# The second layer's weight sums at steps 14 to 50, their transfers asked by GpSimd

### Which function is being tuned?

```python
def reference(q, k, v, moe_w_gate, ..., moe2_w_a, moe2_w_b, moe2_w_out):
    # 4 batches, 8 heads, 576 positions, head dimension 64; each position sees itself and the 63 before it
    x = softmax(q @ k.T / 8, mask=(0 <= rel) & (rel < 64)) @ v      # as (2304 tokens, 512)
    x = (sigmoid(x @ w_gate) * (x @ w_val)) @ w_out                  # 512 -> 1536 -> 512
    return ((x @ w_a) * (x @ w_b)) @ w2_out                          # 512 -> 1536 -> 512
```

### What does the change do?

The steps that carry a weight unit are 14 to 50 (every second one but 24) in place of 2 to 46 (every second one but the multiples of 8). The raw loads and the stores of the units leave the sync queue and stand in GpSimd's program, in its loop over the ring of first-layer weights; there the first two units are loaded at its turns 11 and 12, where the sync queue asked them before its loop. The arithmetic and the bytes are the same.

```diff
-PREP_STEPS = [s for s in range(2, 4 * STEPS, 2) if s % 8 != 0]
+PREP_STEPS = [s for s in range(STEPS + 2, 4 * STEPS + 4, 2) if s != 2 * STEPS]
...
+            def load_weights(t):
+
+                r = p_raw[:, t % 2, :, :]
+                if t >= 2:
+                    pool.wait_ge(p_hi, t - 1)
+                    pool.wait_ge(p_lo, t - 1)
+                for at, i, j in ((0, 0, 0), (3, 0, 1), (7, 1, 0), (6, 1, 1)):
+                    pool.dma_start(r[:, at, :].rearrange("p (t n) -> p t n", t=2),
+                                 prep_block(t, i, j).rearrange("(t p) n -> p t n", p=P)).then_inc(p_in[t % 2], 16)
+
+            def store_weights(t):
+
+                pool.wait_ge(p_hi, t + 1)
+                pool.wait_ge(p_lo, t + 1)
+                pool.dma_start(wprep[t // 2, :, t % 2, :, :],
+                             p_out[:, t % 2, :, :].bitcast(F32)).then_inc(p_stored[t % 2], 16)
...
             for s in range(W_SLOTS, CHUNKS * STEPS):
                 w_ring(s // STEPS, s % STEPS)
+                if s in (STEPS - 1, STEPS):
+                    load_weights(s - STEPS + 1)
                 if prep_at(s - W_SLOTS) is not None:
                     weight_sums(prep_at(s - W_SLOTS))
+                t = prep_at(s - W_SLOTS - 2)
+                if t is not None:
+                    store_weights(t)
+                    if t + 2 < PREP_UNITS:
+                        load_weights(t + 2)
...
@@ the sync queue @@
-            load_weights(0)
-            load_weights(1)
             for s in range(CHUNKS * STEPS):
...
-                t = prep_at(s - 1)
-                if t is not None:
-                    store_weights(t)
-                    if t + 2 < PREP_UNITS:
-                        load_weights(t + 2)
```

More of the change, by code:

```diff
@@ L567, in store_x2 @@
                              staged[:, :, 0:w]).then_inc(stored, 16)
[L569 to L584, removed]
             def load_xr(s):
```

### Where does the old version spend its time?

The page is one execution under the profiler, slowest core; times in us unless marked ns, Lnnn a source line. Parts: engine busy times, 40 slices in busy tenths (PEclk is TensorE's granted clock), DMA queues, the critical chain, the costliest instruction groups (busy, mean ns, idle before and its releaser), DMA issues.

```text
span 969.5 us, 17002 instructions
## 1 busy us (share of the span) xinstructions
PE 921.8 (95%) x6089; PEld 852.0 (88%) x6089; DVE 653.9 (67%) x1332; ACT 473.2 (49%) x968; POOL 188.7 (19%) x270
## 2 busy tenths in 40 slices
PE   8997986799969999899999999999999999999998
PEld 7997875588758788688899999999999999999998
DVE  7677875467757875865667747585766857664757
ACT  7866655456546665653334434424335425243332
POOL 4332332133332322434523100000000000000000
PEclk9998997799999999999999999999999999999999
DMA  9997768947698973884685287766796677767663
GB/s 214 260 258 252 214 195 210 257 139 228 196 248 188 317 243 89 267 294 144 220 338 176 71 296 280 269 230 241 255 384 249 228 256 272 282 247 265 249 243 130
DMA packets 185442, 227.68 MB, mean 235 GB/s; under 512 B 112144, under 2 KB 140048, under 8 KB 183056
## 3 DMA queue, kind: packets, MB, share of 16 engines
q1 hardware_dynamic: 164960, 173.97, 55.8%
q0 software_dynamic: 15200, 50.34, 16.0%
q10 hardware_dynamic: 5200, 2.30, 1.0%
HBM read 178.78 MB, written 42.47 MB: 228 GB/s over the span
## 4 chain that ended last, share of the span: by engine, by line
PE 81%; SPq 9%; issue 4%; DVE 2%; ACT 2%; DMA 1%; ACTq 1%; POOL 0%; DVEq 0%; POOLq 0%
PE ps L916 14%; PE ps L914 14%; PE ps L915 14%; PE ps L771 12%; PE ps L772 12%; PE ps L773 12%; SPq L524 4%; SPq L548 2%; PE ps L766 2%; PE ps L720 1%; SPq L556 1%; SPq L576 1%; DMA blocks_t<-blocked 1%; ACT p_out L1075 1%; ACTq L556 1%
## 5 line engine op out<-in xcount | busy, mean ns | idle before, releaser
L771 PE MATMUL ps<-x_hi,gv_hi 128*128 128x512 f32 (+2 forms) x488 | 179.2, 367 | 1.9 <-issue 1.4
L773 PE MATMUL ps<-x_hi,gv_lo 128*128 128x512 f32 (+2 forms) x488 | 178.0, 365 | 0.0
L772 PE MATMUL ps<-x_lo,gv_hi 128*128 128x512 f32 (+2 forms) x488 | 178.0, 365 | 0.0
L914 PE MATMUL ps<-xc,wc 128*128 128x384 f32 x504 | 170.2, 338 | 0.0
L915 PE MATMUL ps<-xc,wc 128*128 128x384 f32 x504 | 170.2, 338 | 0.0
L916 PE MATMUL ps<-xc,wc 128*128 128x384 f32 x504 | 170.2, 338 | 0.0
L1463 DVE TENSOR_TENSOR tt<-ps,tt 128x384 f32<-128x384 f32 x108 | 59.1, 556 | 83.5 <-PE ps L916 83.1
L257 POOL DMA_DIRECT2D w_raw<-in_moe_w_gate x60 | 45.8, 763 | 341.7 <-DVE wo_lo L1352 335.9
L916 PE MATMUL ps<-wc,hc_lo 128*128 128x256 f32 x378 | 106.9, 283 | 0.0
L914 PE MATMUL ps<-wc,hc_hi 128*128 128x256 f32 x378 | 106.9, 283 | 0.0
L915 PE MATMUL ps<-wc,hc_hi 128*128 128x256 f32 x378 | 106.9, 283 | 0.0
(11 more groups left out here) (120 smaller groups left out, 1663.6 us busy)
## 6 DMA issues: line engine op xcount, KB each, us to landing
wc<-wprep SPq DMA_DIRECT2D x54, 1024.0 KB, 7.0
wc<-wprep SPq DMA_DIRECT2D x54, 768.0 KB, 5.7
wprep<-p_out SPq DMA_DIRECT2D x18, 1792.0 KB, 6.9
w_raw<-in_moe_w_gate POOLq DMA_DIRECT2D x60, 256.0 KB, 3.9
w_raw<-in_moe_w_val POOLq DMA_DIRECT2D x60, 256.0 KB, 4.5
w_raw<-in_moe_w_out POOLq DMA_DIRECT2D x60, 256.0 KB, 4.8
v_nat<-in_v SPq DMA_DIRECT2D x40, 128.0 KB, 5.3
xr<-x_dram SPq DMA_DIRECT2D x3, 1536.0 KB, 9.3
```

The source lines that it names most:

```text
L771: pe.matmul(dst, w_h, m_h, start=first, stop=False)
L772: pe.matmul(dst, w_h, m_l, start=False, stop=False)
L773: return pe.matmul(dst, w_l, m_h, start=False, stop=last)
L914: pe.matmul(dst, s_h, m_h, start=opens, stop=False, skip_group_check=True)
```

### How long did it take before?

| what | before |
|---|---|
| median of three runs | 971.12 us (968.6 to 971.51) |
| the profiled execution's own time | 971.29 us |
| its span in the trace | 969.5 us |
| PE busy | 921.8 us (95%) |
| DVE, ACT, GpSimd busy | 653.9, 473.2, 188.7 us |
| mean granted TensorE clock | 0.979 of full speed |
| first matmul of the second layer | at 564.3 us |
| last DVE part of a weight unit starts | at 486.1 us |
| sync queue: waits at the weight stores (L582) for DVE | 95.1 us in 12 waits, longest 25.5 us |
| GpSimd: waits of its ring of first-layer weights for DVE | 335.9 us in 57 waits, longest 15.0 us |

### Faster or slower?

Change in run time: +0.43%.

| | before | changed |
|---|---|---|
| median of 20 runs | 969.15 us (967.6 to 971.86) | 973.39 us (970.16 to 978.54) |
| ratio | | 1.0043, 95% interval 1.0032 to 1.0054 |
| profiled execution, its span | 971.29, 969.5 us | 974.01, 972.2 us |
| GpSimd busy | 188.7 us | 251.8 us |
| mean granted clock | 0.979 | 0.982 |

A forecast was written before the change was run, and what follows sets the result against it. In the first 430 us PE was taken to wait on the mixing matmul, 37.0 us in ten waits. About 22 us of these and 4 us through the clock make 26 us: 971 - 26 = 945 us, range 929 to 961 us.

The forecast's parts named there:

- The sync queue makes several of the waits: Mixing matmul, L766, first 430 us: asks ahead of the moves delay them one for one, 4.65 us in one stretch.
- GpSimd asks them instead: Weight stores and raw loads leave the sync queue, taking 4.65 us per unit off it; GpSimd, busy 48.5 of 160 us, has room.
- Of the 37.0 us of waits about 22 go: PE's ten waits at the mixing matmul (L766), 37.0 us in all, were to lose about 22 us.
- 4 us come back through the clock: Between 70 and 230 us, clock granted at 0.91 and 0.90 after gaps, about 15 us lost; 4 us were to return.
- Some 6 us in the first chunk: Part of the 22 us: some 6 us gained in the first chunk, where ten asks and more leave the sync queue.
- some 4.65 us on each such wait: Part of the 22 us: about 4.65 us or a little more gained at each of three or four later moves.
- The last units come where PE has no idle time to lose: Units moved to steps 14 to 50 put the last ones where PE has no idle time; no separate size given.
- the adverse mechanism that the forecast had named (a late ring): GpSimd's asks delay first-layer weights about 4 us a unit; half a microsecond at 60 steps, about 985 us; slower's chance 0.05.

### Why was the prediction wrong?

The main cause: the large store of each weight unit, 1,792 KB, no longer stood behind the small moves on one queue. The moves are twelve DMAs of 24 KB for each of eighteen pieces of attention (doubles); they carry the transposed probabilities between partitions, and the mixing matmul waits for them. GpSimd asked the store 0.5 to 3.1 us ahead of eleven of the eighteen sets of moves, and the moves then landed in 4.8 us at the median and not 3.0. PE's waits for those eleven rose from 13.1 to 32.0 us; for the other seven they fell from 26.1 to 9.2. With the store cut to 256 KB at the same place, the raw loads unchanged, the kernel took 943.3 us in place of 973.4; with the whole store put one turn earlier in GpSimd's loop it took 959.3 us; with the new steps alone, the sync queue asking store and loads as before, 953.2 us. Not told apart are the number of bytes and the size of the packets in which they went: on GpSimd's queue the same 42.5 MB of stores and loads made 6,048 packets, on the sync queue 22,176.

**The sync queue makes several of the waits, since what stands ahead of the moves delays them one for one.** Right for three waits. In the kernel before, the moves of three doubles began 7 to 11 us after their transpose (at 150.0, 178.4 and 283.8 us), where transfers of weight units, V and Q were asked first. Their waits of 8.9, 6.3 and 8.7 us became 0.3, 0.5 and 4.3 us. But the first two went with the new steps as well: with them alone, the sync queue still asking, they were 0.2 and 0.3 us, and step 17 of the 60 began at 171.4 us, as against 171.3 with both parts of the change and 195.9 us before. Only the third needed the new queue; with the steps alone it was 7.4 us.

**GpSimd asks them instead; it is busy for 48.5 of 160 us, so it has room.** This is the step that failed. It counted the issue time of the asks and asked whether the new queue could bear it, and took the transfers themselves to be where they were. They were not: leaving the sync queue, the store lost its place behind the moves. The order of that one queue had cost 4.65 us of asks a unit, but it had also kept 1.8 MB away from the moves. The new place in GpSimd's loop, behind the waits of its ring of first-layer weights and four additions or subtractions, put the store right in front of them. The new queue on top of the new steps cost 20 us (973.4 for 953.2), and alone on the old steps 15 us (984.1 for 969.2). Under the Trainium skill, page "DMA: Bandwidth & Descriptors", section "Issuing engines are not separate DMA queues", transfers asked by different engines run on the same 16 DMA engines and interleave, and several issuing engines save only issue time. The traces agree that transfers asked by different engines hold each other up: eight asks of moves took 8.66 us beside a large store asked by another engine, and 4.95 us beside a small one.

**Of the 37.0 us of waits about 22 go, and 4 us come back through the clock.** The waits at the mixing matmul rose to 41.6 us (from 39.6, with 2.6 us that the profile puts down to ScalarE). The seven sets without a store ahead did lose 17 us; the eleven others, whose new waits the sum put at nothing, gained 19. The clock gave little over the span: the granted clock rose from 0.90 to 0.98 between 130 and 230 us, and fell from 0.98 to 0.91 between 330 and 430 us, where the new waits are; over the span it went from 0.979 to 0.982.

**Some 6 us in the first chunk.** Near: step 12, the first of the second chunk, began at 129.3 us and not at 133.9, 4.6 us earlier; a wait of 6.1 us at the mixing matmul became 1.8 there. The larger gain, another 20 us, came between steps 12 and 17, where two of the long waits stood (8.9 and 6.3 us, now 0.3 and 0.5) and the clock rose; the forecast had put some 4.65 us on each such wait. The new steps alone took the kernel to 953.2 us, 16 us less than before.

**The last units come where PE has no idle time to lose.** Wrong by 4 us. From step 48 to 59 the changed kernel took 70.3 us and the one before 66.2; PE stood still 2.2 us at 513.5 us. There GpSimd had asked a store and four loads from 499.6 to 503.1 us and the ring's loads only after them, and ScalarE waited 7.8 us for one of those. That looks like the adverse mechanism that the forecast had named (a late ring), but GpSimd's asking is not needed for it: with the new steps alone, where GpSimd asks no store, the stretch took 71.4 us. With the store cut to 256 KB it took 66.4 us asked by GpSimd and 66.2 us asked by the sync queue, so it is mostly the large store of these late units.

The forecast's sum for that adverse case does not come out: half a microsecond at each of 60 steps is 30 us, which makes 1,001 us and not 985.

### What carries over to other kernels?

A DMA queue in program order does two things: it makes later asks late, and it keeps large transfers behind small urgent ones. Before moving asks to an idle engine, write down at what moment each large transfer will now start and which small transfer with a waiter is asked within its landing time; an engine with room for the asks says nothing on that. When a change has two parts, run each alone: here the steps alone won 16 us and the queue alone cost 15, while both together cost 4. The 4 us told of neither part, and the two do not simply add.

### What was not expected of the hardware?

The large store did not only make the moves land later; the asking itself was slower beside it. The eight asks on the sync queue took 8.66 us (4.96 in the kernel before) and the four on ScalarE's queue 6.30 us (2.72), for transfers of 24 KB each. It went by how shortly before the store had been asked: of the eleven sets, those with the store 0.5 us ahead took 6.3 and 6.4 us for ScalarE's four asks, those with 1.9 us 5.1 to 5.3, and those with 3.1 us 3.8 to 4.0 (once 5.5). In ten of the eleven the four asks thus ended 6.9 to 7.2 us after the store was asked. With the store cut to 256 KB they took 2.7 us in all eleven. On ScalarE this is the engine's own time: it stood idle for 5.80 us before its next work, the copy of kept blocks (2.52 in the kernel before), and DVE then waited 4.94 us for ScalarE's high part of the weight unit (1.97 before).
